# Router scores of the front: transposed tokens as the stationary operand, in token order, in two banks in turns

## The diff under test

Before, the router matrix was the stationary operand: 16 matmuls a group wrote the scores with the router's columns on the partitions (bank 7), ACT copied them to `scoreT`, and in the next iteration PE transposed them back in two transposes into bank 6, after the last group's slots were out. Now each window of `x1A` and `x1B` is the stationary operand and the 32 columns of the router matrix stream past it: 14 matmuls a group, which land in token order. The 8 of the first half run behind the transposes of the second half and the ranks of the group before, ahead of the convolution's second part; the 6 of the second half run at the end of the iteration. Scores and ranks of a group lie in bank 6 or 7 in turns.

```diff
--- before.py
+++ after.py
@@ -98,7 +98,6 @@
         rows = sb("rows", [128, GPB, WPG, ROW])
         x1A = sb("x1A", [128, 2, HALVES[0] * W])
         x1B = sb("x1B", [128, 2, HALVES[0] * W])
-        scoreT = sb("scoreT", [128, 2, W])
         tok_int = sb("tok_int", [128, GPB * WPG], I32)
         tok_num = sb("tok_num", [128, GPB * WPG])
 
@@ -150,8 +149,6 @@
         yT = sb("yT", [128, 2, T])
         out_i = sb("out_i", [128, SUB], I32)
 
-        SC = bank[7][:, 0:2 * W].rearrange("p (h i) -> p h i", i=W)
-
         hot, hot2 = hot_pad[:, WPG:2 * WPG, :], hot2_pad[:, SUB:2 * SUB, :]
 
 
@@ -164,8 +161,8 @@
         win_in = [sem(f"win_in{q}") for q in range(GPB)]
         win_zero, conv_ready, rows_ready, tr_ready, tr_copied = map(sem, (
             "win_zero", "conv_ready", "rows_ready", "tr_ready", "tr_copied"))
-        scoreT_ready, scoreT_copied, scores_ready, z_ready, e_ready, hot_ready, rank_ready = map(sem, (
-            "scoreT_ready", "scoreT_copied", "scores_ready", "z_ready", "e_ready", "hot_ready", "rank_ready"))
+        scores_ready, z_ready, e_ready, hot_ready, rank_ready = map(sem, (
+            "scores_ready", "z_ready", "e_ready", "hot_ready", "rank_ready"))
         slots_ready, route_step, ones_ready, raised, table_step, tables_ready, first_filled, filled = map(sem, (
             "slots_ready", "route_step", "ones_ready", "raised", "table_step", "tables_ready",
             "first_filled", "filled"))
@@ -221,6 +218,12 @@
 
         def bounded(i):
             return nc.s_assert_within(i, 0, PIECES - 1, skip_runtime_bounds_check_because="the branch bounds it")
+
+        def logits(q):
+            return bank[6 + q % 2][0:W, 0:WPG * QUAD].rearrange("p (t c) -> p t c", c=QUAD)
+
+        def ranking(q):
+            return bank[6 + q % 2][:, 256:256 + (WPG + 1) * NB].rearrange("p (t c) -> p t c", c=NB)
 
         def columns(i, size):
 
@@ -509,7 +512,6 @@
                 nc.scalar.copy(w2[:, par, d, 0, :], raw2[:, par, d, :]).then_inc(w_high, 1)
 
             prime(act, tr_copied)
-            prime(act, scoreT_copied)
             prime(act, mix_sems[0]["yT_copied"])
             prime(act, mix_sems[1]["x_high"], 3)
             act.wait_ge(kern_step, 2)
@@ -561,12 +563,6 @@
                     else:
                         with act.If(b < B - 1):
                             rows_out(n + 1, 0)
-                    act.wait_ge(scores_ready, n + 1)
-                    act.wait_ge(scoreT_ready, n + 1)
-                    for half in range(2):
-                        used = HALVES[half] * QUAD
-                        last = nc.scalar.copy(scoreT[0:used, half, :], SC[0:used, half, :])
-                    last.then_inc(scoreT_copied, 1)
                     last_batches(act, b, lambda k: high(k, k, q))
             exp_of(GPB * B - 1)
 
@@ -711,9 +707,6 @@
                 nc.vector.tensor_scalar(t[:, c], t[:, c], -1.0, None, ALU.mult).then_inc(setup_done, 1)
             dve.wait_ge(setup_done, 7)
 
-            LG = bank[6][0:W, 0:WPG * QUAD].rearrange("p (t c) -> p t c", c=QUAD)
-            RK = bank[6][:, 256:256 + (WPG + 1) * NB].rearrange("p (t c) -> p t c", c=NB)
-
             def low1(k, par, i):
                 dve.wait_ge(w_high, (k * PIECES + i) * 2 + 1)
                 c = columns(i, F)
@@ -731,6 +724,7 @@
             with dve.Fori(0, B) as b:
                 for q in range(GPB):
                     n = b * GPB + q
+                    LG, RK = logits(q), ranking(q)
                     step = Steps(route_step, n * STEPS1)
                     dve.wait_ge(scores_ready, n + 2)
                     both = LG[:, :, 1:1 + 2 * E].rearrange("p t (g e) -> p t g e", e=E)
@@ -1029,11 +1023,9 @@
                 conv(0, 0, part)
             warm(24)
             pe.wait_ge(consts_pool, 12)
-            LG = bank[6][0:W, 0:WPG * QUAD].rearrange("p (t c) -> p t c", c=QUAD)
-            RK = bank[6][:, 256:256 + (WPG + 1) * NB].rearrange("p (t c) -> p t c", c=NB)
-
-            def ranks_of(n):
-
+            def ranks_of(n, q):
+
+                RK = ranking(q)
                 pe.wait_ge(z_ready, n + 2)
                 nc.tensor.matmul(RK, before[0:W, :], hot_pad[0:W, WPG:, :], start=True, stop=False)
                 for k in range(1, WPG + 1):
@@ -1041,16 +1033,16 @@
                                             start=False, stop=(k == WPG))
                 last.then_inc(rank_ready, 1)
 
-            def scores_of(n):
-
-                pe.wait_ge(slots_ready, n + 1)
-                pe.wait_ge(scoreT_copied, n + 2)
-                settle(pe)
-                for half in range(2):
-                    used = HALVES[half] * QUAD
-                    last = nc.tensor.transpose(bank[6][0:W, half * 128:half * 128 + used], scoreT[0:used, half, :],
-                                               ident[0:used, 0:used])
-                last.then_inc(scores_ready, 1)
+            def scores_of(n, q, half):
+
+                pe.wait_ge(tr_copied, n * 2 + (half + 2))
+                pe.wait_ge(setup_done, 7)
+                for i in range(HALVES[half]):
+                    o, t = logits(q)[:, half * HALVES[0] + i, :], slice(i * W, (i + 1) * W)
+                    nc.tensor.matmul(o, x1A[:, half, t], routerA[:], start=True, stop=False)
+                    last = nc.tensor.matmul(o, x1B[0:DB, half, t], routerB[0:DB, :], start=False, stop=True)
+                if half:
+                    last.then_inc(scores_ready, 1)
 
             def next_group(q, b, part):
 
@@ -1063,10 +1055,10 @@
             def last_group(q, b, part):
 
                 if q > 0:
-                    part(b * GPB + q - 1)
+                    part(b * GPB + q - 1, q - 1)
                 else:
                     with pe.If(b > 0):
-                        part(b * GPB + q - 1)
+                        part(b * GPB + q - 1, GPB - 1)
 
             with pe.Fori(0, B) as b:
                 for q in range(GPB):
@@ -1079,20 +1071,12 @@
                             nc.tensor.transpose(bank[4][:, i * W:(i + 1) * W], r[:, 0:128], ident[0:W, 0:W])
                             last = nc.tensor.transpose(bank[5][0:DB, i * W:(i + 1) * W], r[:, 128:D], ident[0:W, 0:W])
                         last.then_inc(tr_ready, 1)
-                        last_group(q, b, ranks_of if half else scores_of)
+                        if half:
+                            last_group(q, b, ranks_of)
+                            scores_of(n, q, 0)
                         next_group(q, b, lambda n, q: conv(n, q, half))
-                    pe.wait_ge(tr_copied, n * 2 + 3)
-                    pe.wait_ge(scoreT_copied, n + 1)
-                    pe.wait_ge(setup_done, 7)
-                    for w, xT in ((routerA, x1A), (routerB, x1B)):
-                        for k in range(4):
-                            used = 1 if k == 3 else 2
-                            last = nc.tensor.matmul(SC[k * QUAD:(k + 1) * QUAD, 0:used, :], w[:],
-                                                    xT[:, 0:used, k * W:(k + 1) * W],
-                                                    start=(w is routerA), stop=(w is routerB), skip_group_check=True)
-                    last.then_inc(scoreT_ready, 1)
-            scores_of(GPB * B - 1)
-            ranks_of(GPB * B - 1)
+                    scores_of(n, q, 1)
+            ranks_of(GPB * B - 1, GPB - 1)
 
             LG2 = bank[7][:, T:T + SUB * 2 * E].rearrange("p (t c) -> p t c", c=2 * E)
             RK2 = bank[7][:, T + 64:T + 64 + (SUB + 1) * E].rearrange("p (t c) -> p t c", c=E)
```

## What the kernel has to compute

```python
# x: (4, 3584, 192); causal convolution over 7 positions, one softmaxed kernel for each of 8 heads
out = np.einsum('hk,bskhg->bshg', softmax(weight), x_unfolded)
x = out.reshape(14336, 192)
# MoE 1: 8 experts of 192 -> 1024 -> 192, only for tokens with x @ w_skip > 0
e_idx = np.argmax(x @ w_gate, axis=1)        # gate_w = softmax probability of that expert
x = x + gate_w * (relu(x @ w1[e]) @ w2[e])   # other tokens keep x
# MoE 2: all tokens, top expert of x @ w_gate2, output scaled by
# gate_w * sigmoid(x @ w_output_gate)[e]
out = gate_w * eom[e] * (relu(x @ w1[e]) @ w2[e])
```

## Where the time went without the edit

| what | value |
|---|---|
| time, median of 3 (lowest to highest) | 1110.01 us (1109.54 to 1110.22) |
| the profiled execution: its time, its span | 1111.21 us, 1109.4 us |
| busy share of PE, DVE, ACT, POOL over the span | 95%, 63%, 47%, 34% |
| busy in 30 to 60 us: PE, DVE, ACT, POOL | 25.28, 17.02, 14.80, 22.34 us |
| busy in 120 to 157 us: PE, DVE, ACT, POOL | 23.41, 24.69, 16.09, 28.16 us |
| granted PE clock in 30 to 60, 60 to 90, 90 to 120, 120 to 157, 157 to 178 us | 1.00, 0.95, 0.94, 0.84, 0.74 |

### Its profile

How to read it: one execution, slowest core, us unless ns; L and a number is a source line. 1 busy time by engine, 2 the same in 40 slices (tenths; PEclk the granted TensorE clock), 3 DMA queues, 4 the chain that set the end, 5 groups by cost and what they waited for, 6 DMA issues and landing times.

```text
span 1109.4 us, 31973 instructions
## 1 busy us (share of the span) xinstructions
PE 1050.7 (95%) x8494; PEld 989.5 (89%) x8495; DVE 703.2 (63%) x2252; ACT 525.8 (47%) x1183; POOL 381.5 (34%) x422
## 2 busy tenths in 40 slices
PE   8887758999999999999979999999999999999997
PEld 7666648999999999999879999999999999999997
DVE  1556655877788888878645565655656555565554
ACT  3445532545454444454335454544545455454443
POOL 3677772333332323233312132231323223223212
PEclk9999968999999999999989999999999999999999
DMA  8955244433333434344343343433434344323222
GB/s 233 261 180 158 76 142 126 95 87 81 87 82 87 109 79 98 80 106 97 80 119 79 80 109 71 113 74 87 107 87 106 72 100 95 63 59 70 59 61 50
DMA packets 250379, 111.01 MB, mean 100 GB/s; under 512 B 168683, under 2 KB 245086, under 8 KB 250360
## 3 DMA queue, kind: packets, MB, share of 16 engines
q1 hardware_dynamic: 208496, 62.48, 26.4%
q0 software_dynamic: 14784, 28.96, 7.5%
q10 hardware_dynamic: 27080, 19.36, 6.5%
HBM read 78.57 MB, written 33.88 MB: 101 GB/s over the span
## 4 chain that ended last, share of the span: by engine, by line
PE 81%; SPq 2%; issue 1%; DVE 0%; DMA 0%; POOLq 0%; ACT 0%; DVEq 0%; POOL 0%; ACTq 0%
PE bank L1149 32%; PE bank L1163 26%; PE bank L1170 12%; PE bank L1140 6%; PE bank L1118 2%; PE bank L1117 1%; SPq L259 1%; PE bank L1106 1%; PE bank L1107 1%; SPq L260 1%; DMA xblocks<-buckets 0%; SPq L329 0%; SPq L234 0%; PE bank L1126 0%; SPq L236 0%
## 5 line engine op out<-in xcount | busy, mean ns | idle before, releaser
L1163 PE MATMUL bank<-w,hh 128*128 128x384 f32 x1488 | 444.5, 361 | 0.0
L1170 PE MATMUL bank<-w,hl 128*128 128x192 f32 x1488 | 364.2, 255 | 0.0
L853 DVE SCALAR_TENSOR_TENSOR hl<-bank,hh 128x512 fp32r<-128x512 f32 x372 | 253.0, 689 | 131.0 <-ACT hh L595 129.0
L595 ACT ACTIVATE hh<-bank 128x512 fp32r<-128x512 f32 x372 | 221.6, 598 | 166.8 <-PE bank L1149 161.1
L1170 PEld LDWEIGHTS bank<-w,hl 128*128 128x128 f32 x1488 | 283.2, 191 | 0.0
L1163 PEld LDWEIGHTS bank<-w,hh 128*128 128x128 f32 x1488 | 280.8, 189 | 0.9
L471 POOL DMA_INDIRECT out<-y_rows,out_i x120 | 117.3, 978 | 376.2 <-DVE out_i L930 339.4
L1149 PE MATMUL bank<-xAh,w1h 128*128 128x256 f32 x744 | 223.1, 300 | 0.0
L1149 PE MATMUL bank<-xAh,w1l 128*128 128x256 f32 x744 | 210.4, 283 | 0.0
L1149 PE MATMUL bank<-xB,w1h 128*128 128x256 f32 x744 | 209.6, 282 | 0.0
L1149 PE MATMUL bank<-xAl,w1h 128*128 128x256 f32 x744 | 209.1, 281 | 0.0
(11 more groups left out here) (158 smaller groups left out, 1366.9 us busy)
## 6 DMA issues: line engine op xcount, KB each, us to landing
xkeep<-buckets ACTq DMA_DIRECT2D x93, 196.0 KB, 3.0
xblocks<-buckets SPq DMA_DIRECT2D x564, 32.0 KB, 1.8
xwin<-x SPq DMA_DIRECT2D x16, 672.0 KB
raw<-w_all SPq DMA_DIRECT2D x56, 192.0 KB
raw<-w_all SPq DMA_DIRECT2D x56, 128.0 KB
raw<-w_all SPq DMA_DIRECT2D x112, 64.0 KB
buckets<-filler SPq DMA_DIRECT2D x14, 196.0 KB, 2.1
out<-y_rows,out_i POOLq DMA_INDIRECT x120, 2.4
```

The lines of the kernel that those rows point to most:

```text
L595: nc.scalar.activation(hh[:, 2 * c:2 * c + 2, :].rearrange("p c t -> p (c t)"), bank[c][:], ACT.Relu).then_inc(s["h_high"], 1)
L853: nc.vector.scalar_tensor_tensor(hl[:, 2 * c:2 * c + 2, :].rearrange("p c t -> p (c t)"), bank[c][:], 0.0, h, ALU.max, ALU.subtract).then_ ...
L1163: return nc.tensor.matmul(bank[Y[h]][:, 0:2 * D], hh[:, j, t], w2[:, par, j, :, :].rearrange("p a d -> p (a d)"), start=(j == 0), stop=(j ...
L1170: last = nc.tensor.matmul(bank[Y[h]][:, 0:D], hl[:, j, t], w2[:, par, j, 0, :], start=False, stop=False)
```

## Measured

Change in run time: +3.7%.

| what | before | after |
|---|---|---|
| median of 10 executions (lowest to highest) | 1109.85 us (1107.43 to 1111.10) | 1149.73 us (1144.11 to 1157.20) |
| after / before | | 1.0373, 95% interval 1.0341 to 1.0404 |
| profiled execution's span | 1109.4 us | 1151.3 us |
| mean granted clock over the span | 0.979 | 0.967 |
| first and last slots written (`slot_i`, 16 groups) | 29.84 and 155.36 us | 34.04 and 199.76 us |

The forecast was 1111.1 us in a range of 1107.5 to 1114.0. The kernel also became uneven: twelve executions lie between 1144 and 1157 us, and those with more time at the half clock are the longer ones (spans of 1142.3 us at a mean granted clock of 0.977, 1155.4 us at 0.964). The two profiled executions are 41.9 us apart, the medians 39.9 us.

What follows compares the result with a forecast made beforehand. The prediction took GpSimd's scatters to bound the front. It summed +1.3 us for a later first scatter and -0.5 to +0.7 us at the last group to about +1.2 us, giving 1111.1 us, range 1107.5 to 1114.0.

Steps and rivals of the forecast that it cites:

- In the front GpSimd is the bound: Front: GpSimd's 112 scatters, 1.28 us each with 0.3 us between neighbours, set the pace, not the scores.
- the scatters, which have no gaps, carry that to the last group: Front: a first scatter 1.3 us later makes the last group's scatters later too, as they run without gaps.
- Small matmuls with a wide stationary operand took 0.16 us each: Price on PE of each new score matmul; eight of them were put at 1.3 us.
- It adds eight score matmuls ahead of the convolution's second part: Front, iteration 0: eight matmuls before the convolution that the next group's rows wait for delay the first scatter by 1.3 us.
- Most of what the change removes is off the path: Front: scores 3 us earlier only wait, since slots need ACT's exponential, which comes behind its copies of x1A and x1B.
- +1.3: Front: delay in us of the first scatter by eight added score matmuls, 8 x 0.16.
- -0.5 to +0.7: Last group, in us: earlier scores save about 0.5 at full clock; at a low clock the 14 matmuls take it back.
- The clock was in the forecast as a fraction of a microsecond, at the end only: Last group: at a low clock the 14 matmuls take back the saving of about 0.5 us, within -0.5 to +0.7.

## Afterwards

### Why the prediction was wrong

The main cause: with x as the stationary operand the router scores cost TensorE 14 x 0.337 = 4.7 us a group in place of about 1.3 us, and that makes TensorE, which had idle time, the engine that sets the front's pace. A group takes 10.1 us where GpSimd's seven scatters take 9.0 us and slots had come 8.37 us apart (they run ahead of the scatters: the last slots were out at 155.4 us, the last scatter began at 173.0), and the granted clock falls to its half level in some groups on top. With the seven matmuls on x1B left out and everything else as in the new kernel, the last slots came at 161.6 us, against 199.8 with them and 155.4 before; with all 14 added to the old kernel it took 1202.4 us in place of 1109.5.

- **"In the front GpSimd is the bound", and "the scatters, which have no gaps, carry that to the last group": right for the old kernel, and the step that failed for the new one.** The forecast charged the new matmuls once, as a delay of the first scatter, and took GpSimd's pace, 7 x 1.28 = 9.0 us a group, as fixed. It put what they add to TensorE in every group at nothing, and never asked how far below that pace the engine stood. One iteration of PE in the old kernel:

```profile
54.30 0.32 PE L1079 MATMUL bank<-ident,rows 128*128 128x128 f32 x1 [0.67 <-ACT rows L534]
55.22 0.36 PE L1051 MATMUL bank<-ident,scoreT 128*128 128x128 f32 x2
55.42 1.33 PE L1004 MATMUL bank<-xwin,toep 128*128 128x168 f32 x8
57.92 0.23 PE L1038 MATMUL bank<-hot_pad,before 128*128 128x128 bf16 x1 [0.51 <-DVE score L760]
60.38 0.63 PE L1090 MATMUL bank<-x1A,routerA 128*32 128x256 f32 x8
60.64 0.80 PE L1090 MATMUL bank<-x1B,routerB 128*32 128x128 f32 x8
62.11 0.32 PE L1079 MATMUL bank<-ident,rows 128*128 128x128 f32 x1 [0.67 <-ACT rows L534]
```

From 54.30 to 62.11 it is 7.8 us, of which 0.67 and 0.51 us were idle: 6.6 us of work, 2.4 us of room. The scores cost 1.1 us from 60.38 to where the idle time before 62.11 begins, their transposes 0.2 us (55.22 to 55.42). The change adds 4.7 - 1.3 = 3.4 us. 6.6 + 3.4 = 10.0 us, and 10.1 was measured. GpSimd then waited 60.9 us for slots, 24.5 of them ahead of the first scatter, where it had waited 22.4 us in all. With two of the new matmuls added to the old kernel, inside the room, it took 1111.75 us against 1109.07; with 14, outside it, 1202.4. The cost is not proportional: most of it starts where the second engine passes the first.
- **"Small matmuls with a wide stationary operand took 0.16 us each": the term that was mis-sized.** The row read "0.32 ... x2", and I took it for two matmuls. It was one. An fp32 matmul leaves two records here (the transposes leave one): the program issues the two lines in turns, so two records of one line in a row can only be one instruction, and the new kernel's 112 matmuls of one line left 224 records:

```profile
L1042 PE MATMUL bank<-routerA,x1A x224: 195/296/423, 19.1 to 193.2; 128*128 128x32 f32 x112
```

The description of the change has the same slip: its 16 matmuls of the old form are 16 records of 8 matmuls, while the 14 of the new form are matmuls, with 28 records. The true price is 0.32 to 0.34 us in both traces. The price alone would not have saved the forecast: 8 x 0.337 = 2.7 us in place of 1.3 moves it from 1111.1 to about 1112.5 us, 37 us short. Nor would the sum on PE alone: with 0.16 us the 14 are 2.2 us and the iteration about 7.5 us, below GpSimd's pace. With both right, the change of the bound comes out. The Trainium skill has a line on this ("FP8 and Floating Point Precision", TensorE Precision Notes): true fp32 takes four passes through the array. The trace shows two records for each fp32 matmul and one for fp32r, which agrees with a multiple but doesn't show four.
- **"It adds eight score matmuls ahead of the convolution's second part": counted for their delay alone.** I priced the eight as a delay of the first scatter and left the six at the end out as hidden. The delay was there: by their price they make 2.7 us of the 4.2 us by which the first slots moved (the granted clock was 0.50 from 27 to 30 us, which can account for the rest; no run isolates it). But with all 14 moved to the end of the iteration, off that path, the kernel was slower still, 1176.8 us, with the clock down in every group. What counted was the sum on PE and the clock, not the delay of the start. (The forecast's sum, +1.3 with -0.5 to +0.7, is 0.8 to 2.0, with its middle at 1.4 and not 1.2; that changes nothing.)
- **"Most of what the change removes is off the path": right, and worth little.** ACT's exponential comes behind its copies of the next group, as said; earlier scores waited there (DVE waited 24.7 us for it after, 5.3 before). Removing a copy, two transposes and the wait between banks did little harm, if any: the new order with half of the matmuls is at about 1114 us when the 20.3 us of its two extra expert tiles are taken off its span, against a span of 1109.4 us before.
- **The clock was in the forecast as a fraction of a microsecond, at the end only.** It cost about 14 of the 44.4 us by which the last slots moved (the excess of the five slot intervals in which it was low, 10.8 to 14.5 us, over the 10.1 us of the others), and it is why the executions spread from 1144 to 1157 us. In slices of 5 us in which it fell, PE was busy for all 5.00 us. The Trainium skill ("TensorE: Matmul & The Clock Gate", What's actually happening) ties the gate to how busy the engine has been; taken as the records' busy share, this trace doesn't bear that out.

When the streamed columns went from 32 to 128, a matmul went from 0.337 to 0.417 us; if that is even by column, some 0.3 us don't depend on them. The old form had 32 columns stationary and streamed up to 256, and needed 8 matmuls, 1.1 us; that is the cheap way round. The Trainium skill ("TensorE: Matmul & The Clock Gate", LDWEIGHTS) says that loading the stationary operand takes time by its columns, not by its rows. The trace agrees as to rows: with 64 rows (x1B) and with 128 (x1A) a weight load's record has a median of 0.186 and 0.190 us, and a matmul took the same 0.34 us. As to columns it agrees in direction: the loads of the old form, with 32 columns, have a median of 0.109 us.

Left open: what makes the clock fall. With fourteen such matmuls in a row it fell in every group, with eight and six apart in three groups and at the end, with the faster fp32r form once a group. With 128 streamed columns in each the dips lay elsewhere and the mean clock was no higher. No run isolates it.

### What to carry to other kernels

When a stage is bound by one engine, work out the slack of the second before adding work to it: the time of one iteration less the second engine's idle time in it, against the pace of the engine that is the bound. Charge added work in every period, not only where it delays the start. Price an instruction from start to start of two different instructions in the timeline, and check the record count against the program before dividing by "xN". For a product of a long matrix of tokens with a matrix of few columns, making the tokens stationary saves the transposes but pays a load for every 128 tokens; in fp32 that was here 3.6 times the TensorE time of the old form with its transposes (4.7 against 1.3 us a group).

### What the runs showed that I had not expected

- A matmul with 128 stationary columns and 32 streamed took 0.337 us in fp32 (two records), 0.212 us in fp32r (one record) and 0.417 us in fp32 with 128 streamed columns: neither half the records nor four times the columns changed it in proportion.
- The granted clock fell to 0.50 while PE was busy without a gap. Moving eight matmuls from one place of a full iteration to another cost 27 us (1149.7 to 1176.8) with PE busy throughout in both: the mean granted clock of the profiled executions went from 0.967 to 0.942. Span times (1 - clock) is 38.0 us for the one and 68.1 us for the other, a difference of 30 us that is enough for it.
- Two extra matmuls a group in the old kernel went along with a clock of 1.00 from 30 to 120 us, where it had been 0.95 and 0.94 in the last two thirds.
